# Pooled attention and a mish feed-forward: piece sums on GpSimd, a lag of five, first loads over two queues, first splits made during attention

## The diff under test

- GpSimd multiplies the two piece sums of a tile by their shrink factors (`weigh`), one tile ahead of its normalization; VectorE's `sum_tile` keeps the sum and the reciprocal, two steps behind the scores instead of one. The small buffers have six places instead of four (`N_S`).
- LAG is five instead of four. The first key part of the next pair is turned at the step after the one before (`K_AT`).
- The queries of pair 0 and the second half of its keys are issued on ScalarE's queue, the first half on the sync queue; the queries of pair 1 are issued ahead of its keys. From pair 2 on the queries also go ahead of the keys.
- The first token block is split in 8 parts, one per step from step 136, and the first three w_in blocks in 12 parts, one in two steps from step 108. For this w_in_hi 0 to 2 lie in SBUF behind what attention uses.
- The first mish and the split of its result stand in step 146 on ScalarE and VectorE, ahead of the last turned tiles.

```diff
     N_P = 9
-    LAG = 4
+    N_S = 6
+    LAG = 5
+    SUM_LAG = 2
     VISITS = [[(0, 2), (2, 4), (4, 6), (6, 8), (8, 9)], [(0, 3), (3, 5), (5, 7), (7, 9)]]
-    K_AT = [0, 2, 4]
+    K_AT = [1, 2, 4]
     Q_AT = [3, 5, 7]
...
         HIDDEN_AT = [N_TILES, N_TILES + 2]
+        MISH_AT = N_TILES + 2
+        W_AT = [N_TILES - 36 + 2 * n for n in range(12)]
+        X_AT = [N_TILES - 8 + n for n in range(8)]
+        def w_piece(n):
+            return n // 4, n % 4
+        def x_piece(n):
+            return n // 2, slice(n % 2 * (CH // 2), (n % 2 + 1) * (CH // 2))
+        def x_parts(c):
+            return len(X_AT) + c
+        def w_in_parts(n):
+            return 4 * (n + 1) if n < 3 else 12 + n - 2
         def y_tiles(c):
...
             return 16 * sum(1 if c < B else 2 for j, (c, _) in enumerate(Y_TILES[:i]) if j % 2 == i % 2)
+        def load_k_half(eng, p, half):
+            own, other = half * HALF, (1 - half) * HALF
+            rows, shifted, t = slice(own, own + HALF), slice(other, other + HALF), KB // 2 + 1 - half
+            eng.dma_start(k_raw[rows, 0:t, 0, :], k_d[p, 0, rows, 0:t]).then_inc(k_loaded, 16)
+            eng.dma_start(k_raw[rows, 0:t, 1, :], k_d[p, 1, shifted, KB - t:KB]).then_inc(k_loaded, 16)
+            eng.dma_start(k_raw[rows, t:KB, 0, :], k_d[p, 1, shifted, 0:KB - t]).then_inc(k_loaded, 16)
+            eng.dma_start(k_raw[rows, t:KB, 1, :], k_d[p, 0, rows, t:KB]).then_inc(k_loaded, 16)
+        def load_q_pair(eng, p):
+            eng.dma_start(q_raw[:].rearrange("p a i x d -> p a (i x d)"), q_main_d(p)).then_inc(q_loaded, 16)
+            for h in range(2):
+                eng.dma_start(q_tail[h * TAIL:(h + 1) * TAIL].rearrange("p x d -> p (x d)"),
+                              q_tail_d(p, h)).then_inc(q_loaded, 16)
         block = ctx.enter_context(nc.Block())
...
         def _(sp):
-            def load_k(p):
+            def load_k(p, halves=(0, 1)):
                 wait(sp, kp_full, 3 * p)
-                for half in range(2):
-                    own, other = half * HALF, (1 - half) * HALF
-                    rows, shifted, t = slice(own, own + HALF), slice(other, other + HALF), KB // 2 + 1 - half
-                    sp.dma_start(k_raw[rows, 0:t, 0, :], k_d[p, 0, rows, 0:t]).then_inc(k_loaded, 16)
-                    sp.dma_start(k_raw[rows, 0:t, 1, :], k_d[p, 1, shifted, KB - t:KB]).then_inc(k_loaded, 16)
-                    sp.dma_start(k_raw[rows, t:KB, 0, :], k_d[p, 1, shifted, 0:KB - t]).then_inc(k_loaded, 16)
-                    sp.dma_start(k_raw[rows, t:KB, 1, :], k_d[p, 0, rows, t:KB]).then_inc(k_loaded, 16)
+                for half in halves:
+                    load_k_half(sp, p, half)
             def load_q(p):
                 wait(sp, q_summed, p)
-                sp.dma_start(q_raw[:].rearrange("p a i x d -> p a (i x d)"), q_main_d(p)).then_inc(q_loaded, 16)
-                for h in range(2):
-                    sp.dma_start(q_tail[h * TAIL:(h + 1) * TAIL].rearrange("p x d -> p (x d)"),
-                                 q_tail_d(p, h)).then_inc(q_loaded, 16)
+                load_q_pair(sp, p)
             def load_v(p):
...
                     sp.dma_start(v_sb[p % 2][:, :, h, :], v_d[p, :, h]).then_inc(v_loaded[p % 2], 16)
-            load_k(0)
-            load_q(0)
+            load_k(0, (0,))
+            load_q(1)
             load_k(1)
-            load_q(1)
             load_v(0)
...
             for p in range(2, PAIRS):
+                load_q(p)
                 load_k(p)
-                load_q(p)
                 if p > 2:
...
                 pool.tensor_tensor(q_sum[:, 8], one, other, ALU.add).then_inc(q_summed, 1)
+            def weigh(r):
+                pool.wait_ge(exp_done, 2 * r + 2)
+                pool.wait_ge(shrink_done, r + 1)
+                if r >= N_S:
+                    pool.wait_ge(sum_done, r + 1 - N_S)
+                pool.tensor_tensor(row_sum[:, r % N_S, 0:2], piece_sum[:, r % N_S], shrink[:, r % N_S],
+                                   ALU.mult).then_inc(weighed, 1)
             def normalize(r):
                 pool.wait_ge(recip_done, r + 1)
-                pool.tensor_tensor(factor[:, r % 2], shrink[:, r % 4], recip[:, r % 4:r % 4 + 1].to_broadcast([PART, 2]),
+                pool.tensor_tensor(factor[:, r % 2], shrink[:, r % N_S], recip[:, r % N_S:r % N_S + 1].to_broadcast([PART, 2]),
                                    ALU.mult).then_inc(factor_done, 1)
...
                 if c == 0:
-                    pe.wait_ge(w_in_lo_done, n + 1)
+                    pe.wait_ge(w_in_lo_done, w_in_parts(n))
                 if i < 2:
...
                 if n == 0:
-                    pe.wait_ge(x_lo_done, c + 1)
+                    pe.wait_ge(x_lo_done, x_parts(c))
                 dst = h_slot(i)
...
                 act.activation(w_out_hi[n][:], w_out_raw[n][:], ACT.Copy).then_inc(w_out_hi_done, 1)
+            def first_x_hi_part(n):
+                a, cols = x_piece(n)
+                act.wait_ge(x_done, 2 * HP)
+                act.activation(x_hi[:, a, cols], xT[:, a, cols], ACT.Copy).then_inc(x_hi_done, 1)
+            def first_w_in_hi_part(i):
+                n, a = w_piece(i)
+                act.wait_ge(w_in_loaded, 16 * NG)
+                act.activation(w_in_hi[n][:, a], w_in_raw[:, n, a], ACT.Copy).then_inc(w_in_hi_done, 1)
             def x_hi_part(c):
-                act.wait_ge(x_done, UNITS if c else 2 * HP)
-                if c:
-                    act.wait_ge(h_full, UNIT_AT[c - 1, units_of(c - 1) - 1] + 1)
+                act.wait_ge(x_done, UNITS)
+                act.wait_ge(h_full, UNIT_AT[c - 1, units_of(c - 1) - 1] + 1)
                 tok = tokens(c)
...
                     act.activation(o_sb[i % 2][:], y_ps[tt][:], ACT.Copy).then_inc(y_read, 1)
+            load_q_pair(act, 0)
+            load_k_half(act, 0, 1)
             for i in range(3):
...
                     (keep_keys if kind == "keys" else keep_queries)(i)
+                if step in W_AT:
+                    first_w_in_hi_part(W_AT.index(step))
+                if step in X_AT:
+                    first_x_hi_part(X_AT.index(step))
                 if step < N_TILES:
...
                         keep_x(u)
-                if step == N_TILES:
-                    act.wait_ge(w_in_loaded, 16 * NG)
-                    x_hi_part(0)
-                    w_in_hi_part(0)
-                    w_in_hi_part(1)
-                    w_in_hi_part(2)
+                if step == MISH_AT:
+                    mish(0)
             for i in range(N_UNITS):
...
                     x_hi_part(c + 1)
-                mish(i)
+                if i > 0:
+                    mish(i)
                 if c == 0:
...
                 dve.wait_ge(s_full, 2 * (2 * r + j + 1))
-                if j == 0 and r >= 4:
-                    dve.wait_ge(shrink_done, r - 3)
-                dve.reduce_max(neg_max[:, r % 4, j:j + 1], scores_of(j), axis=AX.XY, negate=True).then_inc(max_done, 1)
+                if j == 0 and r >= N_S:
+                    dve.wait_ge(shrink_done, r + 1 - N_S)
+                dve.reduce_max(neg_max[:, r % N_S, j:j + 1], scores_of(j), axis=AX.XY, negate=True).then_inc(max_done, 1)
             def max_tile(r):
                 dve.wait_ge(max_done, 2 * r + 2)
-                dve.tensor_reduce(low[:, r % 4:r % 4 + 1], neg_max[:, r % 4], AX.X, ALU.min).then_inc(low_done, 1)
+                dve.tensor_reduce(low[:, r % N_S:r % N_S + 1], neg_max[:, r % N_S], AX.X, ALU.min).then_inc(low_done, 1)
             def sum_tile(r):
-                dve.wait_ge(exp_done, 2 * r + 2)
-                dve.wait_ge(shrink_done, r + 1)
-                dve.tensor_tensor(row_sum[:, r % 4, 0:2], piece_sum[:, r % 4], shrink[:, r % 4],
-                                  ALU.mult).then_inc(weighed, 1)
                 dve.wait_ge(weighed, r + 1)
-                dve.reduce_sum(sums[:, r % 4:r % 4 + 1], row_sum[:, r % 4, :], axis=AX.X).then_inc(sum_done, 1)
+                dve.reduce_sum(sums[:, r % N_S:r % N_S + 1], row_sum[:, r % N_S, :], axis=AX.X).then_inc(sum_done, 1)
                 dve.wait_ge(sum_done, r + 1)
-                if r >= 4:
-                    dve.wait_ge(p_ready, r - 3)
-                dve.reciprocal(recip[:, r % 4:r % 4 + 1], sums[:, r % 4:r % 4 + 1]).then_inc(recip_done, 1)
+                if r >= N_S:
+                    dve.wait_ge(p_ready, r + 1 - N_S)
+                dve.reciprocal(recip[:, r % N_S:r % N_S + 1], sums[:, r % N_S:r % N_S + 1]).then_inc(recip_done, 1)
             def keep_turned(r):
...
                                   ALU.subtract).then_inc(w_out_lo_done, 1)
+            def first_x_lo_part(n):
+                a, cols = x_piece(n)
+                dve.wait_ge(x_hi_done, n + 1)
+                dve.tensor_tensor(x_lo[:, a, cols], xT[:, a, cols], x_hi[:, a, cols].bitcast(F32),
+                                  ALU.subtract).then_inc(x_lo_done, 1)
```

(65 more changed lines are left out.)

## What the kernel has to compute

```python
# 4 batches, 8 heads, 1152 tokens, head width 64; d_model 512, d_ff 2048; all float32
q_pool = q.reshape(B, H, S // 2, 2, D).mean(axis=3)
scores = scale * np.matmul(q_pool, k.transpose(0, 1, 3, 2))
scores = scores - np.max(scores, axis=-1, keepdims=True)
attn = np.exp(scores)
attn = attn / (np.sum(attn, axis=-1, keepdims=True) + 1e-09)
x = (attn @ v).transpose(0, 2, 1, 3).reshape(B * S // 2, H * D)
h = x @ w_in
sp = np.where(h > 20.0, h, np.log1p(np.exp(np.minimum(h, 20.0))))
out = (h * np.tanh(sp)) @ w_out
```

## The kernel as it stood

| | before |
|---|---|
| median of 3 runs | 918.14 us (915.7 to 920.14) |
| the profiled execution: time | 918.8 us |
| its span | 917.0 us |
| mean granted TensorE clock | 0.993 |
| TensorE busy | 873.0 us (95%) |
| VectorE busy | 513.6 us (56%) |
| ScalarE busy | 467.7 us (51%) |
| GpSimd busy | 374.2 us (41%) |

### Profiler output for the unedited kernel

The page is one execution under the profiler, slowest core; times in us unless marked ns, Lnnn a source line. Parts: engine busy times, 40 slices in busy tenths (PEclk is TensorE's granted clock), DMA queues, the critical chain, the costliest instruction groups (busy, mean ns, idle before and its releaser), DMA issues.

```text
span 917.0 us, 19285 instructions
## 1 busy us (share of the span) xinstructions
PE 873.0 (95%) x7406; PEld 653.6 (71%) x7406; DVE 513.6 (56%) x1104; ACT 467.7 (51%) x1229; POOL 374.2 (41%) x340
## 2 busy tenths in 40 slices
PE   4989999999999999999996989999999999999998
PEld 3656666666667666666664778888888888888896
DVE  2979888888888888888898153322121112112210
ACT  3868878878788887788786152210012101100110
POOL 1688778877787778776876000000000000000000
PEclk9999999999999999999998999999999999999999
DMA  5902331133113321232010130000001000100010
GB/s 133 258 16 65 79 80 29 53 79 79 37 44 80 79 53 35 72 79 62 20 29 1 60 125 1 1 33 14 1 1 46 1 0 1 46 1 1 1 46 23
DMA packets 92314, 42.65 MB, mean 47 GB/s; under 512 B 77632, under 2 KB 83776, under 8 KB 92224
## 3 DMA queue, kind: packets, MB, share of 16 engines
q1 hardware_dynamic: 92224, 41.43, 16.9%
HBM read 36.70 MB, written 4.72 MB: 45 GB/s over the span
## 4 chain that ended last, share of the span: by engine, by line
PE 76%; DVE 10%; ACT 5%; issue 4%; SPq 4%; DMA 1%; POOL 1%; ACTq 0%; DVEq 0%
PE o_ps L553 13%; PE s_ps L473 10%; PE s_ps L577 7%; PE s_ps L578 7%; PE s_ps L579 7%; DVE neg_max L750 5%; PE ring L599 5%; PE ring L598 5%; PE ring L600 5%; PE ring L500 5%; DVE row_sum L760 3%; PE ring L529 3%; PE o_ps L598 2%; PE o_ps L599 2%; PE o_ps L600 2%
## 5 line engine op out<-in xcount | busy, mean ns | idle before, releaser
L422 POOL TENSOR_TENSOR probs<-probs,factor 128x1152 f32<-128x1152 f32 x144 | 303.6, 2108 | 11.3
L649 ACT ACTIVATE probs<-s_ps,neg_max 128x576 f32<-128x576 f32 x288 | 211.4, 741 | 81.2 <-DVE neg_max L750 79.9
L750 DVE TENSOR_REDUCE neg_max<-s_ps 128x1 f32<-128x576 f32 x288 | 205.1, 752 | 54.9 <-PE s_ps L473 54.2
L473 PE MATMUL s_ps<-kT,qT 64*128 64x288 f32 (+1 forms) x1280 | 204.3, 436 | 11.7 <-ACT probs L649 10.9
L793 DVE CAST g_hi<-t_sb 128x1024 fp32r<-128x1024 f32 x36 | 25.0, 694 | 269.4 <-PE ring L600 260.9
L553 PE MATMUL o_ps<-pT,v 128*64 128x320 f32 (+1 forms) x1152 | 171.4, 419 | 0.4 <-ACT xT L671 0.4
L695 ACT ACTIVATE t_sb<-s_ps 128x1024 f32<-128x1024 f32 x36 | 36.9, 1026 | 252.8 <-PE s_ps L579 251.4
L665 ACT ACTIVATE pT<-ring 128x512 f32<-128x512 f32 (+1 forms) x288 | 127.3, 442 | 30.5 <-PE ring L534 27.7
L473 PEld LDWEIGHTS s_ps<-kT,qT 64*128 64x128 f32 (+1 forms) x1280 | 114.6, 181 | 38.5 <-ACT probs L649 27.7
L577 PE MATMUL s_ps<-x_hi,w_in_hi 128*128 128x512 f32 (+1 forms) x320 | 119.2, 372 | 9.7 <-DVE w_in_lo L776 6.6
L500 PEld LDWEIGHTS ring<-ident,probs 64*128 64x128 f32 x2304 | 105.1, 139 | 24.4 <-issue 14.5
(11 more groups left out here) (52 smaller groups left out, 978.9 us busy)
## 6 DMA issues: line engine op xcount, KB each, us to landing
v<-in_v_dram SPq DMA_DIRECT2D x32, 288.0 KB, 4.1
q_raw<-in_q_dram SPq DMA_DIRECT2D x16, 512.0 KB, 3.9
k_raw<-in_k_dram SPq DMA_DIRECT2D x64, 80.0 KB, 2.7
k_raw<-in_k_dram SPq DMA_DIRECT2D x64, 64.0 KB, 2.6
w_in_raw<-in_moe_w_in_dram SPq DMA_DIRECT2D x8, 512.0 KB, 8.0
w_out_raw<-in_moe_w_out_dram SPq DMA_DIRECT2D x8, 512.0 KB, 5.3
out_dram<-o_sb SPq DMA_DIRECT2D x16, 256.0 KB, 2.3
q_tail<-in_q_dram SPq DMA_DIRECT2D x32, 32.0 KB, 3.3
```

What stands on the lines that cost most here:

```text
L422: pool.tensor_tensor(pieces, pieces, by, ALU.mult).then_inc(p_ready, 1)
L473: last = pe.matmul(dst, qT[p % 2][rows, q_cols(g, n)], kT[p % 2][rows, k_cols(g, half, j)], start=True, stop=True)
L649: act.activation(probs[r % N_P][:].rearrange("p (a c) -> p a c", a=2)[:, :, j * PW:(j + 1) * PW], scores_of(j), ACT.Exp, bias=neg_max[:, r ...
L750: dve.reduce_max(neg_max[:, r % 4, j:j + 1], scores_of(j), axis=AX.XY, negate=True).then_inc(max_done, 1)
```

## Expected

TensorE was taken to bound the kernel, over nine tenths busy almost everywhere, so only its waits or low clock could be gained. Terms 9.3 + 3.0 + 4.1 + 1.8 + 2 - 1.5 - 1 = 17.7 us gave 900.5 us, range 892 to 909.

## Measured

Change in run time: -3.6%.

| | before | after |
|---|---|---|
| median | 918.84 us (915.7 to 920.14) | 884.93 us (884.39 to 886.88) |
| ratio | | 0.964, 95% interval 0.961 to 0.9669 |
| span of the profiled execution | 917.0 us | 882.4 us |

The account below looks back on a forecast made before the run.

Parts of the forecast that it names:

- Steady part of attention: Inside attention, TensorE waits 10.9 us for exponentials; VectorE losing one small operation and a wait per tile may give 2 us.
- Small parts into the last 36 tiles: Late in attention: the small parts put into the last 36 tiles give about 1.5 us back.
- Hand-over and first mish: Attention to feed-forward: w_in_lo wait and low clock vanish, 9.3 us; mish ahead of attention's tail removes 3.0 us t_sb wait.
- Second pair: Third pair's queries load ahead of its keys, so GpSimd is not late: 2.9 us waiting, about 1.2 us lowered clock.
- Start: At the front, two queues take away the 1.8 us wait for the first query sum.
- emptier first steps: At the start of attention, one more step of lag leaves the first steps emptier, costing 1 us.
- the first keys: At the front, they gain little, because the last of them still stand behind seven issues on one queue.
- The way to a slower kernel: In attention, weighing on GpSimd makes its period exceed TensorE's 3 us per tile; 0.25 us wait each, 36 us: 936 us.

## Afterwards

### Why the prediction was right on the direction and too small

The kernel went from 918.84 to 884.93 us, about twice the gain of 17.7 us that was forecast. By the profiles 34.6 us are saved: 8.4 up to the end of the second pair of heads, 16.2 in the pairs 3 to 15, 10.1 from there to the end. The forecast had 4.9, 0.5 and 12.3 us for the three.

The main cause, and the part that the forecast missed, is a wait between two engines. VectorE weighed the two piece sums of each tile with a multiply that reads two tensors in SBUF, and where GpSimd's 2.11 us normalization was under way, this 0.15 us multiply ended only with it, up to 2.09 us after its start. The next row maxima stood behind it on VectorE, and so did the exponentials and the next scores. Replacing this multiply by two operations with one tensor input each, and nothing else, took the kernel before from 918.99 to 902.98 us, a ratio of 0.9823 (0.9787 to 0.9858). Putting the multiply back on VectorE in the changed kernel took that from 884.93 to 900.41 us (ratio 0.964 to 0.9789).

The Trainium skill, SBUF — State Buffer, section "Who interferes with whom", states that a VectorE instruction with two SBUF inputs contends with a GpSimd instruction that reads SBUF, and that whichever issues second blocks until the first has finished. By that rule a two-input operation waits in full, however small it is. The traces of the kernels with the multiply on VectorE agree: 149 ns at the least and 2092 ns at the most for 128x2 elements, with its end 14 ns behind GpSimd's at one tile where it took 2.01 us, and 202 to 215 ns at all times in the form with one tensor input.

Point by point:

- **Steady part of attention, the step that failed.** The forecast took 2 us for "one small operation and a wait per tile" less on VectorE and gave 1.5 us back for the small parts. Measured over the pairs 3 to 15 the net saving is 16.2 us; with the weighing changed alone (on GpSimd, sums two steps behind, a lag of five) it was 18.1 us over the same pairs, where the sum had 2. Two readings misled. First, the operation was priced by its work; its row in the profile had a median of 322 and a most of 2092 ns where the least was 149. Second, the room was judged by TensorE's matmul waits for exponentials, 10.9 us. The weight loads of the same matmuls stood 27.7 us for exponentials before and 14.2 us after:

```profile
L473 PEld LDWEIGHTS s_ps<-kT,qT 64*128 64x128 f32 (+1 forms) x1280 | 114.6, 181 | 38.5 <-ACT probs L649 27.7 <-issue 1.0
```

```profile
L518 PEld LDWEIGHTS s_ps<-kT,qT 64*128 64x128 f32 (+1 forms) x1280 | 115.2, 180 | 26.9 <-ACT probs L694 14.2 <-issue 1.4
```

  The first row is of before (columns: busy us, mean ns, idle before, its releasers), the second of after. The weight loads' wait fell by 13.5 us, the matmuls' by only 7.5. A part of what the pairs gained was no idle time of the matmuls at all. From 160 to 300 us, before and then after (length, busy us and count of PE, PEld, DVE, ACT, POOL, PEclk, DMA):

```profile
160.00:300.00 140.00, 135.47 (x1636) 91.97 (x1632) 121.57 (x294) 113.55 (x335) 110.46 (x98) 1.00 0.24 61
160.00:300.00 140.00, 138.81 (x1715) 96.63 (x1715) 106.38 (x264) 119.86 (x354) 121.24 (x148) 1.00 0.25 60
```

  TensorE's idle time fell by 3.3 us, 2.4% of the stretch, while the matmuls done rose by 4.8%: at the same granted clock one matmul is shown busy for 82.8 ns before and 80.9 after. So a share of 95% busy, and the waits shown for matmuls, put the room too low here.

- **Small parts into the last 36 tiles.** Priced at 1.5 us. The three full pairs that hold most of them took 29.6, 29.3 and 29.7 us against 28.56 of the pairs ahead, 2.8 us more in all; with the weighing alone changed, and no such parts, these three took 28.6 us each. The direction was right, the price too low. Three of the twelve w_in_lo parts, which read two tensors, were long as well: 1.5 to 1.7 us where the least is 0.41, 3.6 us more in all. How much of the 2.8 us is theirs no run separates.

```profile
L846 DVE TENSOR_TENSOR w_in_lo<-w_in_raw,w_in_hi x12: 405/422/1702, 356.9 to 428.8; 128x256 fp32r<-128x256 f32 x12
```

- **Hand-over and first mish.** Forecast 9.3 + 3.0 us. The waits of 6.6 and 3.0 us and the stretch at 0.50 clock are gone as forecast. From the last pair to the end 10.1 us are saved, 2.2 us less than the sum. An estimate for the rest: with a lag of five one more tile is turned and multiplied after the last scores, and in the chain of waits a tile's turning and values there take 0.5 + 0.1 + 1.0 us. No run shows this: with the hand-over of before, the time from the last maxima to the end was 424.4 us with a lag of five, and 423.6 to 424.4 in three profiles with a lag of four.

- **Second pair.** Forecast 4.1 us, by queries that arrive ahead of keys. The pair is 4.8 us shorter, of which some 1.4 us are the steady gain. With the order of the two loads alone turned back the second pair took 35.5 us instead of 29.1 in the profile, but the timed difference of 3.9 us is within the overlap of the intervals. There GpSimd waited 5.3 us for the third pair's queries, in the changed kernel not at all. Right in mechanism; the size is between about 3 and 6 us by the profiles. One thing it did not reckon with: with the weighing changed alone, the second pair still ended at 78.9 us (78.7 before, 70.4 in the changed kernel), since faster steps only waited longer for those queries. So the new loads also set free what the weighing gains in the first two pairs.

- **Start.** Forecast 1.8 us, less 1 us for emptier first steps. The first maxima end 2.1 us earlier and the first pair is 1.5 us shorter, so the longer lag cost nothing that shows. The three terms up to the end of the second pair (4.1 + 1.8 - 1) were 4.9 us of forecast and 8.4 us measured, with the steady gain of two pairs, some 2.8 us, in the latter. As forecast, the first keys gained nothing: the wait for them was 8.6 and is 8.5 us.

- **The way to a slower kernel, 936 us: weighing on GpSimd makes its period longer than TensorE's, and each tile waits 0.25 us.** It did not happen. The operation takes 196 ns there in the median, GpSimd is busy for 121 of the 140 us from 160 to 300 us, and with the lag of five TensorE never waited for GpSimd in the steady part. With a lag of four it did, 0.4 us a pair, and the kernel with the weighing alone changed took 909.24 instead of 900.48 us.

### What to carry to other kernels

Look at the spread of a small operation, not at its mean or its size: here an operation with two SBUF inputs on VectorE that took 0.15 us at the least and 2.1 us at the most, the length of GpSimd's longest, was waiting for GpSimd, as its ends just behind GpSimd's showed, and one with a single tensor input and a per-partition scalar did not wait. If it stands ahead of the work that feeds TensorE, three lines may be worth much, here 16 us of 919, without any change of the pipeline. Judge how much TensorE is held up by the idle time of its weight loads as well as of its matmuls, and when a step of a chain is put off by one turn, check how long each result lies ready before its reader and lengthen the lag where it is less than a turn.

### What the hardware showed that was not expected

- The wait is for the whole of GpSimd's instruction: of the 144 multiplies of the kernel before, 61 took 149 to 154 ns and 83 took 201 to 2092 ns, and each of the 83 ended 12 to 19 ns behind the end of an instruction of GpSimd, whether it had started 0.12 us after that one (2.01 us long) or 1.7 us after (0.41 us long). None of the 144 ended while an instruction of GpSimd that had started earlier was under way; of the 288 one-input operations in the same place, 174 did.
- Two elements per partition suffice for it. The summed excess over 149 ns a tile was 45.7 us of VectorE's 513.6 busy us before; nothing in the share of busy time tells it from work.
- The large splits at the hand-over met it as well. The first x_lo block took 4.07 us there, while GpSimd was still at its last tiles; the blocks of the same size in the feed-forward part, where GpSimd is idle, took 2.29 us. It ended 2.14 us behind GpSimd's last instruction, so nearly all of its work came after the wait. The three w_in_lo splits follow on VectorE without a gap, so by this estimate some 1.8 us of the 6.6 us wait for w_in_lo was this wait, too.
- It goes the other way as well: in the changed kernel 19 of GpSimd's 288 small multiplies took 296 to 379 ns instead of some 195, and each of these ended 53 to 58 ns behind the end of a two-input split on VectorE (w_in_lo or x_lo). In the kernel with the weighing changed alone, which has no such splits inside attention, none took over 201 ns.
- A tensor_scalar on one element per partition took 202 to 215 ns in all 576 cases of two runs beside GpSimd's normalizations, a two-input multiply without a wait 149 ns: the safe form costs 0.05 us more an operation, and as two of them are needed here, 0.41 us a tile instead of 0.15.
